# An attention loop on one core: the VectorE's order within a batch, where a small constant lies, and a branch hint

## The diff under test

In the VectorE's loop over batches the low half of a turned batch, which stood last in an iteration, now stands two iterations later behind the first of the four masked units. The 1e-9 lies in a second column beside each row sum, so that the addition of two operands becomes a reduction over a pair. TensorE's loop is made with a hint for its branch back.

```diff
-        s_min, s_sum, s_inv = (short_mem.place("s_" + n, [P, BUFS, 4], F32) for n in ["min", "sum", "inv"])
-        eps = short_mem.place("eps", [P, 4], F32)
+        s_min, s_inv = (short_mem.place("s_" + n, [P, BUFS, 4], F32) for n in ["min", "inv"])
+        s_sum = short_mem.place("s_sum", [P, BUFS, 4, 2], F32)
...
-                                   accum_out=s_sum[:, buf, u:u + 1]).then_inc(s_exp, 1)
+                                   accum_out=s_sum[:, buf, u, 0:1]).then_inc(s_exp, 1)
...
-            then(dve.memset(eps[:, :], 1e-9))
+            then(dve.memset(s_sum[:, :, :, 1:2], 1e-9))
...
-            def s_mask(n):
+            def s_mask(n, units=range(4)):
...
-                for u in range(4):
+                for u in units:
...
-                dve.tensor_tensor(s_inv[:, buf, :], s_sum[:, buf, :], eps[:, :], ALU.add).then_inc(s_added, 1)
+                dve.tensor_reduce(s_inv[:, buf, :], s_sum[:, buf, :, :], AX.X, ALU.add).then_inc(s_added, 1)
...
                 for n in range(BATCHES):
                     if n + 2 < BATCHES:
-                        s_mask(n + 2)
+                        s_mask(n + 2, range(1))
+                    if 2 <= n < BATCHES - 1:
+                        s_low(n - 2)
+                    if n + 2 < BATCHES:
+                        s_mask(n + 2, range(1, 4))
...
-                    if n >= 1:
+                    if n >= BATCHES - 2:
                         s_low(n - 1)
...
-                with pe.Fori(0, 3) as lap:
+                with nc.Fori(0, 3, engines=(pe.engine,), hint_back_edge=True) as lap:
```

## What the kernel has to compute

```python
scores = scale * np.matmul(q, k.transpose(0, 1, 3, 2))      # 2 x 8 heads, 768 tokens, 64 wide
scores = np.where(is_sink | in_window, scores, -1e9)         # 4 sinks, window of 128
scores = scores - np.max(scores, axis=-1, keepdims=True)
a = np.exp(scores)
a = a / (np.sum(a, axis=-1, keepdims=True) + 1e-09)
x = np.matmul(a, v)                                          # laid out as 1536 tokens x 512
x = square(maximum(x @ w_in, 0)) @ w_out                     # dense layer, 2048 hidden
out = top-2 of 8 experts, relu(x @ w1[e]) @ w2[e], weighted
```

## The kernel as it stood

| | before |
|---|---|
| median of 3 runs (lowest to highest) | 710.6 us (710.16 to 712.47) |
| the profiled execution: its own time / its span | 711.62 us / 709.8 us |
| busy share of the span: PE, DVE, ACT, POOL | 98%, 45%, 39%, 17% |
| attention, first turn to the last one in an undisturbed step | 18 to 88 us of the span |
| granted TensorE clock between 8 and 97 us | 1.00 |
| `s_invert`'s addition, 24 times: shortest, median, longest | 147, 149, 1205 ns |
| VectorE's waits for ScalarE ahead of `s_low`, 8 to 97 us | 8.3 us in 15 waits |

### One profiled run, no edit

The page is one execution under the profiler, slowest core; times in us unless marked ns, Lnnn a source line. Parts: engine busy times, 40 slices in busy tenths (PEclk is TensorE's granted clock), DMA queues, the critical chain, the costliest instruction groups (busy, mean ns, idle before and its releaser), DMA issues.

```text
span 709.8 us, 12450 instructions
## 1 busy us (share of the span) xinstructions
PE 696.9 (98%) x4976; PEld 623.0 (88%) x4976; DVE 318.8 (45%) x790; ACT 280.0 (39%) x563; POOL 119.5 (17%) x137
## 2 busy tenths in 40 slices
PE   8999999999999999999999999999999999999995
PEld 7888878888788887888889889999999999999984
DVE  6899845422313423124656164625344352625310
ACT  4777734322222223122632162535344444535310
POOL 4178000000000040000604211011110203021122
PEclk9999999999999999999999999999999999999999
DMA  8899309930000030004515809091735638181133
GB/s 252 255 326 294 116 8 367 388 110 1 0 1 1 0 122 1 0 1 150 194 46 217 245 9 316 5 306 24 270 66 191 145 93 232 47 286 25 24 40 47
DMA packets 40099, 92.63 MB, mean 130 GB/s; under 512 B 6762, under 2 KB 7018, under 8 KB 40042
## 3 DMA queue, kind: packets, MB, share of 16 engines
q1 hardware_dynamic: 33368, 78.21, 32.3%
q0 software_dynamic: 6528, 13.66, 9.5%
q10 hardware_dynamic: 146, 0.00, 0.0%
HBM read 67.03 MB, written 24.82 MB: 129 GB/s over the span
## 4 chain that ended last, share of the span: by engine, by line
PE 85%; ACT 7%; DVE 5%; issue 1%; POOL 1%; POOLq 0%; DVEq 0%
PE ps L1673 21%; PE ps L1480 18%; PE ps L1567 17%; PE ps L1706 15%; PE ps L1689 6%; ACT s_probs L687 4%; DVE s_probs L983 2%; PE ps L1659 2%; PE ps L1718 1%; ACT s_probsT L693 1%; PE ps L1575 1%; PE ps L1594 1%; PE ps L1588 1%; DVE s_inv L1016 1%; PE ps L1450 1%
## 5 line engine op out<-in xcount | busy, mean ns | idle before, releaser
L619 POOL DMA_INDIRECT out<-y_sb,meta_tok x32 | 52.2, 1631 | 262.7 <-ACT y_sb L856 143.0
L1208 DVE TENSOR_TENSOR w_lo<-w_raw,w_hi 128x2048 fp32r<-128x2048 f32 x36 | 82.5, 2291 | 27.1 <-ACT w_hi L794 27.0
L1269 DVE SCALAR_TENSOR_TENSOR hT_lo<-ps,hT_hi 128x416 fp32r<-128x416 f32 (+2 forms) x64 | 37.8, 592 | 118.2 <-ACT hT_hi L830 118.2
L993 DVE SCALAR_TENSOR_TENSOR g_sb<-ps,g_sb 128x512 f32<-128x512 f32 x48 | 33.2, 692 | 119.5 <-ACT g_sb L707 119.2
L707 ACT ACTIVATE g_sb<-ps 128x512 f32<-128x512 f32 x48 | 28.7, 597 | 142.1 <-PE ps L1480 140.7
L1567 PE MATMUL ps<-w_hi,gT_hi 128*128 128x512 f32 x184 | 72.5, 394 | 0.5 <-DVE gT_lo L1005 0.3
L1567 PE MATMUL ps<-w_lo,gT_hi 128*128 128x512 f32 x184 | 72.5, 394 | 0.0
L1567 PE MATMUL ps<-w_hi,gT_lo 128*128 128x512 f32 x184 | 71.5, 389 | 0.0
L1706 PE MATMUL ps<-hT_hi,w_hi 128*128 128x416 f32 x192 | 69.5, 362 | 0.0
L830 ACT ACTIVATE hT_hi<-ps 128x416 fp32r<-128x416 f32 (+2 forms) x64 | 33.1, 517 | 92.0 <-PE ps L1673 91.9
L794 ACT ACTIVATE w_hi<-w_raw 128x2048 fp32r<-128x2048 f32 x36 | 68.9, 1915 | 0.0
(11 more groups left out here) (188 smaller groups left out, 1223.7 us busy)
## 6 DMA issues: line engine op xcount, KB each, us to landing
w_raw<-w SPq DMA_DIRECT2D x32, 1024.0 KB, 9.3
v_sb<-v SPq DMA_DIRECT2D x8, 832.0 KB, 5.1
expert_rows<-pad_rows SPq DMA_DIRECT2D x24, 262.0 KB, 8.5
xg<-expert_rows SPq DMA_DIRECT2D x24, 212.9 KB
w_raw<-w_in SPq DMA_DIRECT2D x4, 1024.0 KB, 8.9
w_raw<-w_out SPq DMA_DIRECT2D x4, 1024.0 KB, 9.4
out<-pad_rows SPq DMA_DIRECT2D x16, 256.0 KB, 9.2
vt_sb<-v_tail SPq DMA_DIRECT2D x8, 480.0 KB, 7.0
```

Of the source, the lines that this page charges most:

```text
L619: pool.indirect_dma_start(out=out, out_offset=bass.IndirectOffsetOnAxis(ap=meta_tok[0:rows, s, t:t + 1], axis=0), in_=y_sb[0:rows, n % 2, ...
L993: dve.scalar_tensor_tensor(g_sb[:, b, :], ps[:, l1_bank(f, first), :], 0.0, g_sb[:, b, :], ALU.max, ALU.mult)\
L1208: dve.tensor_tensor(piece(w_lo, s, i), piece(w_raw, s, i), piece(w_hi, s, i).bitcast(F32), ALU.subtract).then_inc(ready, 1)
L1269: dve.scalar_tensor_tensor(hT_lo[:, fs[0]:fs[-1] + 1, cols], ps[:, H_BANKS[i % 3], 0:len(fs) * n].rearrange("p (f s) -> p f s", s=n), 0.0, ...
```

## A guess before measuring

Attention was taken as paced by a new ring through VectorE's later low half: 3.33 + 0.18 = 3.51 us a step, twenty 70.2 against 69.43 us, 0.8 us more; everything behind only shifts. Forecast 711.1 us, range 708.8 to 712.6.

## Measured

Change in run time: +1.0%.

| | before | after |
|---|---|---|
| median (lowest to highest) | 711.27 us (709.96 to 712.47), 6 runs | 719.09 us (715.37 to 720.24), 6 runs |
| ratio of the times, 95% interval | | 1.0105 (1.0083 to 1.0128) |
| profiled execution: time / span | 711.62 / 709.8 us | 717.09 / 715.2 us |
| TensorE busy | 98% | 98% |

The change costs 1.05%, by the ratio 7.5 us (5.9 to 9.1). That is outside the predicted range. The busy share of TensorE doesn't show it; the timeline does.

What follows compares the result with a forecast made beforehand.

Steps and rivals of the forecast that it cites:

- the hint: Hint on the way back of TensorE's loop: no wait seen there that it could remove; no time was set for it.
- the ring: Attention steps: TensorE's turn needs the low half, now written after the first masked unit of the step's own scores; 3.51 us a step.
- The old ring: Attention before: VectorE's low half waits for ScalarE's high half, delaying the mask ScalarE awaits; 3.47 us a step, broken by the change.
- Its sum: Twenty attention steps of 3.51 us make 70.2 us against 69.43 before: 0.8 us more.
- The stalls of the addition: Addition in the inversion, during the attention steps: median 149 ns, longest 1205 ns; the pair reduction might escape them.
- The rival: Attention: low half comes in time, TensorE holds 3.33 us in all 20 steps, 2.8 us go: 707.8 us; faster had chance 0.17.

## Review

### Why the prediction failed on the hint and held on the ring

**The main cause, which was missed: the hint on TensorE's loop.** The prediction dismissed it in one sentence ("I see no wait at the loop's way back that the hint could remove") and gave it a price of zero. The sentence is true: in the kernel before, the first way back takes 1.39 us from a turn to the next scores, as within a lap. The step that failed was to conclude from "it can't gain" that it can't cost. The hint was added alone to the kernel before, and the time rose by 5.7 us (716.55 against 710.75). It was taken out of the change, and the time fell from 719.09 to 712.80 us, from 1.05% above the kernel before to 0.33%, some 5.1 us by the ratios. The cost doesn't lie at the way back but at the loop's end: there TensorE issues three of the 32 scores of the next step and then nothing for 3 us, and works the next 3 us at a granted clock of 0.50. From turn to turn that step takes 8.37 us; without the hint it takes 3.53: 4.8 us of the 5.1 to 5.7. The rest is not located. With a loop of two laps instead of three the hole moved from 84 to 62 us, to the new end.

What TensorE waits for in the hole can be read from the transfers of instructions, packets of 16 KB. In the three kernels with the hint (the whole change, the hint alone, the hint with two laps) one packet lies in the hole, and the scores go on 1.5 us after its end in all three, also where it started 2.6 us late and the hole was 5.16 us long. Without the hint one packet starts between 40.0 and 40.6 us, at the first way back; it is missing with the hint. So without the hint the code behind the loop was brought in during the first lap, at no visible cost, and lay ready at the end; with the hint it had to be fetched when it was needed. That the hint turns the fetch away from the code behind the loop is inferred from these packets; they carry no addresses. The Trainium skill's page "Runtime: NRT & Kernel Launch", section "Instruction fetch mechanics", says that the sequencer fetches code in 16 KiB blocks in sequence and that a taken branch whose target is outside the current two-page window forces a fetch before execution can go on. The size agrees with the packets here. The stall does not: a lap has 888 matmuls and weight loads, over three packets at about 276 each, yet the branch to its start was free (1.39 us in the kernel before) and laps two and three fetched nothing; what waited was the code behind the branch that wasn't taken.

**The ring was right.** The prediction said that the low half, put behind the first masked unit, would delay the next turn: scores, mask 1.25 us after their start, 0.30 us to the next instruction, 0.41 us of low half, 0.15 us to the turn, 2.11 us in all instead of 1.93, and so a step of 3.51 us. Measured with the change without the hint: 2.11 us (83.58 to 85.69), and 3.53 us a step. With the low half cut to half its width the step fell to 3.40 us, so the ring sets the pace. The old ring did break: VectorE's waits for ScalarE ahead of the low half went from 8.3 us in 15 waits to 0.4 us in one.

**Its sum was a little small.** Forecast were 0.8 us over 20 steps. Without the hint the 20 steps took 71.19 us (18.04 to 89.23) against 69.43 before: 1.8 us. The step is 0.02 us longer than worked out (0.4 us over 20), and most of the rest is one step of 4.26 us instead of 3.53 early in the first lap, with 0.90 us in which TensorE waits for nothing that the profile names. The forecast set twenty equal steps against the 69.43 us of the kernel before, which hold such a delay in the same step (3.97 us); the term for it was left out. The timed difference was 2.3 us (1.1 to 3.6), so even without the hint the time, 712.80 us, lay just above the upper end of the forecast range, 712.6.

**The stalls of the addition** of 1e-9 did vanish: 147 to 1205 ns became 146 to 150 ns. What that gave is contained in the 1.8 us of the 20 steps and was not measured by itself; the longer ring took more.

**The rival** (TensorE holding 3.33 us a step, 707.8 us) didn't come: no step runs at that distance; the shortest of the 20 took 3.42 us, in the whole change and in the change without the hint.

### What to carry to other kernels

If the packets are read rightly, a hint on a loop's way back is a choice between two places that code can be fetched from: look at what follows the loop's last lap, not only at the jump that it is meant for, and give it a price before it is put in. If no wait is seen at the jump, there is nothing to win; this loop paid 4.8 us once for two jumps that were free without the hint.

When a wait for the previous batch is taken away by moving an operation to later, draw the ring that the new place makes, from the first instruction that it now waits behind to the one that waits for it. Here that ring could be added up from single rows to a hundredth of a microsecond, and it made the step longer (3.53 us) than the kernel before had it on average (3.47).

### What the runs showed of the hardware

- A hole in TensorE's stream costs more behind it (some 3.4 us became 4.8): the granted clock was 1.00 up to 84 us, and 0.50 from 87.6 to 90.8 us. In all three kernels with the hint the first stretch behind the hole has 0.50.
- Straight code can run dry too: in the first lap, near 35 us, five of the six kernels have 0.4 to 0.9 us of "issue" (a wait for nothing that the profile names) among the transposes of one step. In all six these transposes go on 1.3 to 1.5 us after the end of an instruction packet that starts between 32.2 and 34.1 us. With the hint alone that packet was the latest, and the stop, which the profile puts down to ScalarE, 2.5 us.
- VectorE's addition of two operands from SBUF (128x4) took up to 1205 ns, and only between 36 and 69 us, while GpSimd subtracted in SBUF (33.8 to 69.8 us, 1.28 us each). The reduction over the same sums, with one operand, never took over 150 ns, in a trace with the same subtractions. The Trainium skill's page "SBUF — State Buffer", section "SBUF: two separate sides", says that VectorE with two SBUF inputs and GpSimd share a pair of ports, and that the one that comes second waits for the whole instruction of the other; the 1.2 us of the longest case and the 1.28 us of GpSimd's instruction agree.
- In the steady steps after the change the chain of waits lies on TensorE throughout, though each turn stands 0.18 us later than it could (2.11 us behind its scores instead of 1.93). The profile models the ends of matmuls; that this is what covers the gap is inferred. The distance between starts shows it.
